# Second expert's weights fetched behind the first tile's load; last expert tiles reordered, the first group's gates taken one tile further on

**Profile.** The page is one execution under the profiler, slowest core; times in us unless marked ns, Lnnn a source line. Parts: engine busy times, 40 slices in busy tenths (PEclk is TensorE's granted clock), DMA queues, the critical chain, the costliest instruction groups (busy, mean ns, idle before and its releaser), DMA issues.

```text
span 1157.5 us, 19423 instructions
## 1 busy us (share of the span) xinstructions
PE 1100.7 (95%) x5973; PEld 904.6 (78%) x5974; DVE 915.0 (79%) x1830; ACT 586.7 (51%) x1055; POOL 256.8 (22%) x189
## 2 busy tenths in 40 slices
PE   5999899949999999999998999999999999999997
PEld 4777687738888888888876888888888888888886
DVE  6788788747888787878785996987987896986975
ACT  5776677612232323232244665655655655665663
POOL 1111110136556636745600001001000000100101
PEclk9999999959999999999999999999999999999999
DMA  8987662158676858867623002001001001000000
GB/s 198 314 213 191 193 157 56 40 212 265 207 248 227 300 191 285 278 219 276 239 80 128 1 1 72 3 1 60 14 0 46 27 0 46 27 0 1 37 1 37
DMA packets 138137, 141.45 MB, mean 122 GB/s; under 512 B 100448, under 2 KB 100448, under 8 KB 137056
## 3 DMA queue, kind: packets, MB, share of 16 engines
q0 software_dynamic: 27584, 92.48, 22.7%
q1 hardware_dynamic: 110496, 48.26, 15.4%
HBM read 117.65 MB, written 23.32 MB: 122 GB/s over the span
## 4 chain that ended last, share of the span: by engine, by line
PE 80%; DVE 11%; issue 3%; ACT 3%; DMA 2%; POOL 1%; SPq 0%; DVEq 0%; POOLq 0%; ACTq 0%
PE bank L1023 22%; PE bank L1025 22%; PE bank L1024 22%; PE bank L870 3%; PE bank L907 3%; PE bank L883 2%; PE bank L851 2%; PE bank L927 2%; DVE prob L1240 1%; PE bank L1018 1%; DMA routed_x<-xt,slot_now 1%; DVE poly L1587 1%; DVE poly L1585 1%; PE bank L1089 1%; DVE poly L1600 1%
## 5 line engine op out<-in xcount | busy, mean ns | idle before, releaser
L1478 DVE STREAM_TRANSPOSE bank<-hbuf 32x256 f32<-32x256 f32 x464 | 211.5, 456 | 61.9 <-ACT hbuf L695 55.5
L450 POOL TENSOR_TENSOR w_lo<-stage,w_hi 128x2048 fp32r<-128x2048 f32 x32 | 147.6, 4612 | 58.5 <-issue 21.4
L1023 PE MATMUL bank<-x2Th,w_hi 128*128 128x512 f32 x384 | 149.6, 390 | 1.6 <-ACT ybuf L706 1.0
L1023 PE MATMUL bank<-w_hi,gh 128*128 128x512 f32 x384 | 150.5, 392 | 0.3 <-DVE gl L1609 0.3
L1025 PE MATMUL bank<-w_hi,gl 128*128 128x512 f32 x384 | 149.5, 389 | 0.0
L1024 PE MATMUL bank<-w_lo,gh 128*128 128x512 f32 x384 | 149.4, 389 | 0.0
L1024 PE MATMUL bank<-x2Tl,w_hi 128*128 128x512 f32 x384 | 149.4, 389 | 0.0
L1025 PE MATMUL bank<-x2Th,w_lo 128*128 128x512 f32 x384 | 149.4, 389 | 0.0
L580 POOL DMA_INDIRECT out_dram<-stage,ids x24 | 27.4, 1142 | 516.2 <-ACT stage L799 498.2
L1023 PE MATMUL bank<-w_hi,hTh 128*128 x248 | 99.8, 403 | 1.6 <-issue 1.6
L1023 PE MATMUL bank<-w_hi,xTh 128*128 (+1 forms) x248 | 97.7, 394 | 2.2 <-DVE xTl L1466 1.5
(11 more groups left out here) (206 smaller groups left out, 2230.7 us busy)
## 6 DMA issues: line engine op xcount, KB each, us to landing
w_hi<-in_moe_w_dram POOLq DMA_DIRECT2D x32, 1024.0 KB, 6.6
stage<-in_moe_w_dram POOLq DMA_DIRECT2D x32, 1024.0 KB, 8.0
xg<-routed_x SPq DMA_DIRECT2D x31, 256.0 KB, 3.9
routed_y<-ybuf SPq DMA_DIRECT2D x31, 256.0 KB, 2.7
x<-routed_y SPq DMA_DIRECT2D x6, 1056.0 KB, 5.2
kraw<-in_k_dram SPq DMA_DIRECT2D x24, 256.0 KB, 4.2
qraw<-in_q_dram SPq DMA_DIRECT2D x24, 256.0 KB, 4.3
vraw<-in_v_dram SPq DMA_DIRECT2D x24, 256.0 KB, 4.0
```

The costliest lines, as they stand in the source:

```text
L450: pool.tensor_tensor(w_lo[:, at:at + CH], stage[:, c % 2, :], w_hi[:, at:at + CH].bitcast(F32), ALU.subtract).then_inc(chunk_ready, 1)
L1023: pe.matmul(dst, lhs_hi, rhs_hi, start=first, stop=False)
L1478: ins = dve.transpose(HB_ps[k][r * QD:(r + 1) * QD, :, q % 2 * QD:(q % 2 + 1) * QD], rows)
```

**Starting point.**

| what | value |
|---|---|
| median of three runs | 1159.46 us (1158.18 to 1160.2) |
| the profiled execution: time, span | 1159.18 us, 1157.5 us |
| PE busy | 1100.7 us (95%) |
| chain that ended last: PE, DVE | 80%, 11% |
| PE idle from 225 us on, longest: before the first x transpose, before L1005 | 10.3 us, 4.2 us |
| POOL idle from 250 to 600 us until a matmul freed a weight buffer (L472) | 62.6 us in 10 waits |
| granted PE clock, share of full: 244 to 250, 250 to 256, 256 to 262 us | 0.50, 0.50, 0.98 |
| DVE scaling of the first group (L1538), four instructions from 597.71 us | 1.68 us |
| load of the first group's x2 (L378) issued at | 572.93 us |
| ACT's last copy of an expert tile out of Y_ps (L706), start | 615.48 us, after an idle time of 6.66 us that ended with a store of routed_y |

**Computes.**

```python
logits = x @ w_gate                       # x: 3072 tokens x 512
expert_idx = np.argmax(logits, axis=1)
probs = softmax(logits); gate_w = probs[np.arange(N), expert_idx]
for e in range(8):
    mask = expert_idx == e
    h = np.maximum(x[mask] @ w1[e], 0.0)  # 512 -> 1024
    out[mask] = gate_w[mask, None] * (h @ w2[e])   # 1024 -> 512
...
h = x @ w_in                              # 512 -> 2048
P = a[0] + a[1] * h + a[2] * h2 + a[3] * h3
Q = 1.0 + np.abs(b[0]) * np.abs(h) + np.abs(b[1]) * h2
return (P / (Q + 1e-06)) @ w_out          # 2048 -> 512
```

**Change tried.** POOL waits, before it fetches the first two chunks of expert 1, until x of tile 0 has landed. SP issues the load of the first x2 two turns of its loop (four tiles) earlier. DVE takes the gates' shift ahead of tile MT-2 and their scaling before that tile's low parts; ACT's exponential moves along. At the end PE transposes the last hidden tile before `moe_down(MT-2)`, so the last tile gets buffers of its own for its hidden parts (hLh, hLl, over poly and quot_b) and writes its result to bank 0 instead of bank 4 (YL_ps). PE waits for the last copy out of it at the first `down` of the dense stage, no longer before the first `up`. A wait for the low parts of the tile before is added in `turn_end_h`.

```diff
@@ -161,9 +161,13 @@
         x2 = over("x2", [P, G, RW])
         x2Th = over("x2Th", [P, KB, G * P], F32R)
         x2Tl = over("x2Tl", [P, KB, G * P], F32R)
+        poly_at = free[1]
         poly = over("poly", [P, 2, G * P])
+        quot_at = free[1]
         quot_b = over("quot_b", [P, 2, G * P])
         rec_b, _ = place("rec_b", [P, 2, G * P], F32, free[1])
+        hLh, _ = place("hLh", [P, FB, P], F32R, poly_at)
+        hLl, _ = place("hLl", [P, FB, P], F32R, quot_at)
         ybuf = over("ybuf", [P, DM])
 
         free = [hi1, tail0]
@@ -187,6 +191,7 @@
         HT_ps = bank[2:4]
         HB_ps = [bank[2 + k].rearrange("p (j n) -> p j n", j=FB) for k in range(2)]
         Y_ps = bank[4]
+        YL_ps = bank[0]
         O2_ps = bank[0:4]
         pair_ps = [psum[:, (4 + 2 * r) * 512:(6 + 2 * r) * 512].rearrange("p (k n) -> p k n", k=2) for r in range(2)]
         first_ps = psum[:, 5 * 512:7 * 512].rearrange("p (k n) -> p k n", k=2)
@@ -390,12 +395,19 @@
             load_x(4, 0)
             sp.wait_ge(dest_ready, 1)
             store_y(0)
-            with sp.Fori(0, (MT - 5) // 2) as tp:
+            def pair_of_tiles(tp):
                 for r in range(2):
                     load_x(2 * tp + r + 5, (r + 1) % 2)
                     store_y(2 * tp + r + 1)
+
+            FIRST_IN = (MT - 5) // 2 - 2
+            with sp.Fori(0, FIRST_IN) as tp:
+                pair_of_tiles(tp)
+            assert 2 * FIRST_IN >= G + E - 1
             sp.wait_ge(y_out, 32 * (G + E - 1))
             load_x2(0)
+            with sp.Fori(FIRST_IN, (MT - 5) // 2) as tp:
+                pair_of_tiles(tp)
             for t in range(MT - 4, MT):
                 store_y(t)
             sp.wait_ge(y_out, 32 * MT)
@@ -535,6 +547,7 @@
                 batch(b)
             batch(B - 1, last=True)
 
+            pool.wait_ge(xg_in[0], 16)
             for c in range(2):
                 pool.wait_ge(chunk_ready, c + 3)
                 fetch(c, expert_src(1)[c], XK[c])
@@ -698,12 +711,12 @@
                 act.wait_ge(xg_ps, t + 1)
                 act.activation(xTh[:, :, :], X_ps[:, :].rearrange("p (j n) -> p j n", j=KB), ACT.Copy).then_inc(xg_hi, 1)
 
-            def moe_y(t, first=False):
+            def moe_y(t, first=False, src=Y_ps):
                 if not first:
 
                     act.wait_ge(y_out, 32 * t)
                 act.wait_ge(tile_done, t + 2)
-                act.activation(ybuf[:, :], Y_ps[:, :], ACT.Copy).then_inc(y_sb, 1)
+                act.activation(ybuf[:, :], src[:, :], ACT.Copy).then_inc(y_sb, 1)
 
             def moe_ht(t):
                 for k in range(2):
@@ -720,8 +733,12 @@
             moe_x(0)
             moe_h(0); moe_x(1); end_ht(0, hTh)
             moe_h(1); moe_x(2); moe_y(0, True); moe_ht(1)
-            with act.Fori(2, MT - 1) as t:
+            def act_tile(t):
                 moe_h(t); moe_x(t + 1); moe_y(t - 1); moe_ht(t)
+
+            with act.Fori(2, MT - 2) as t:
+                act_tile(t)
+
             def gate_exp(g):
                 act.wait_ge(g_shift, 2 * (g + 1))
                 act.activation(glog[:, :, :], glog[:, :, :], ACT.Exp).then_inc(g_exp, 1)
@@ -735,14 +752,15 @@
                 act.activation(w_hi[:, SET + c * CH:SET + (c + 1) * CH], stage[:, c % 2, :], ACT.Copy).then_inc(chunk_hi, 1)
 
             gate_exp(0)
+            act_tile(MT - 2)
             moe_h(MT - 1)
             x2_high(0, 0, first_ps)
-
+            end_ht(2, hLh)
             split_high(0)
             split_high(1)
-            moe_y(MT - 2); end_ht(2, hTh)
+            moe_y(MT - 2)
             x2_high(0, 1, first_ps)
-            moe_y(MT - 1)
+            moe_y(MT - 1, src=YL_ps)
 
             act.wait_ge(coef_ready, 1)
 
@@ -1038,15 +1056,16 @@
                                    j == 0, j == KB - 1)
                     mm.then_inc(h_ps, 1)
 
-            def moe_down(t, off, e):
+            def moe_down(t, off, e, dst=Y_ps, hi=hTh, lo=hTl):
 
                 pe.wait_ge(chunk_ready, e * 4 + 4)
                 pe.wait_ge(ht_lo, 2 * t + 2)
 
-                pe.wait_ge(y_sb, t + 1)
+                if dst is Y_ps:
+                    pe.wait_ge(y_sb, t + 1)
                 for j in range(FB):
                     at = off + SET // 2 + j * DM
-                    mm = three(Y_ps[:, :], hTh[:, j, :], hTl[:, j, :], w_hi[:, ds(at, DM)], w_lo[:, ds(at, DM)],
+                    mm = three(dst[:, :], hi[:, j, :], lo[:, j, :], w_hi[:, ds(at, DM)], w_lo[:, ds(at, DM)],
                                j == 0, j == FB - 1)
                 mm.then_inc(tile_done, 1)
 
@@ -1057,6 +1076,9 @@
                 moe_up(t + 1, off_up, e)
 
             def turn_end_h(t):
+
+                if t > 0:
+                    pe.wait_ge(ht_lo, 2 * t)
                 for n in range(2):
                     pe.wait_ge(h_sb, 2 * t + n + 1)
                     for j in range(4):
@@ -1092,10 +1114,10 @@
             off_down, off_last = weights_at(MT - 2), weights_at(MT - 1)
             e_down, e_last = expert_of(MT - 2), expert_of(MT - 1)
             turn_x2(0, 0, first_ps)
+            turn_end_h(MT - 1)
             moe_down(MT - 2, off_down, e_down)
-            turn_end_h(MT - 1)
             turn_x2(0, 1, first_ps)
-            moe_down(MT - 1, off_last, e_last)
+            moe_down(MT - 1, off_last, e_last, YL_ps, hLh, hLl)
 
             def up(g, p, halves=False):
                 n = g * PAIRS + p
@@ -1116,6 +1138,9 @@
 
             def down(g, p, again, halves=False):
                 n = g * PAIRS + p
+                if not again and p == 0:
+
+                    pe.wait_ge(y_sb, MT + 1)
                 if not again and p % 2 == 0:
                     pe.wait_ge(out_ready, p // 2 + 1)
                 pe.wait_ge(g_lo, n + 1)
@@ -1153,7 +1178,7 @@
                 if not last:
                     turn_x2(g + 1, 1, pair_ps[1])
 
-            pe.wait_ge(y_sb, MT + 1)
+            pe.wait_ge(y_sb, MT)
             pe.wait_ge(chunk_ready, 4 * (E + 1))
             group(0, False, False)
             with pe.Fori(1, NG - 1) as g:
@@ -1512,9 +1537,12 @@
             tl(dve.tensor_tensor(coef[:, 4:6], coef[:, 4:6], small[:, 0:2], ALU.max))
             dve.sem_inc(coef_ready, 1)
 
+            def dve_tile(t):
+                turn_h(t, 0); moe_x(t + 1); turn_h(t, 1); moe_ht(t)
+
             moe_x(1); end_ht(0, hTh, hTl)
-            with dve.Fori(1, MT - 1) as t:
-                turn_h(t, 0); moe_x(t + 1); turn_h(t, 1); moe_ht(t)
+            with dve.Fori(1, MT - 2) as t:
+                dve_tile(t)
 
             def gate_shift(g):
 
@@ -1558,11 +1586,13 @@
                     .then_inc(out_ready, 1)
 
             gate_shift(0)
+            turn_h(MT - 2, 0); moe_x(MT - 1); turn_h(MT - 2, 1)
             gate_scale(0)
+            moe_ht(MT - 2)
             x2_low(0, 0, first_ps)
+            end_ht(MT - 1, hLh, hLl)
             split_low(0)
             split_low(1)
-            end_ht(MT - 1, hTh, hTl)
             x2_low(0, 1, first_ps)
 
             CE = 1.0 + 1e-6
```

**After the run.** The edit saved 0.72% of the run time.

The median fell from 1159.39 us to 1150.93 us (1150.32 to 1151.38, four runs each way): ratio 0.9928, 95% interval 0.991 to 0.9945. The prediction was 1151.6 us with a range of 1148.5 to 1155.5.

A forecast was written before the change was run, and what follows sets the result against it. PE was taken to bound the kernel, busy 95% of the span, so only its idle time at the expert stage's two ends could be gained: 1159.5 - 4.0 - 3.9 = 1151.6 us, range 1148.5 to 1155.5.

The forecast's parts named there:

- The start: Expert stage's start: with the fetches behind it, x's load takes some 2.8 us, so PE starts 4.0 us earlier.
- The price at the start: Expert 1's fetches start some 6 us later; its first split moves by 1 to 3 us, absorbed by POOL's 62.6 us idle.
- the slow clock would move along with the start: Expert stage's start: the clock rises about 4 us after the dense matmuls begin, the same interval as before.
- The way to the slower side: Expert 1's split falls behind its first tile, weights lag several experts, PE waits over 7.9 us: about 1163 us; slower: 0.04.
- The end: Expert stage's end: three PE idle times, 4.5 us, nearly go, less 0.6 us of new idle time: gain 3.9 us.
- the 0.6 us of new idle time: Expert stage's end: DVE scales before tile MT-2's low parts, for which the last hidden transpose waits; 0.6 us allowed.
- One attribution: Expert stage's end: the reorder covers 1.58 us by `moe_down(MT-2)`; bank 0, wanted two products later, drops the 1.05 us.

**Why the prediction was right.**

**The main cause.** The kernel is 8.5 us faster because PE stands idle less at the two ends of the expert stage, where it had waited; its work is the same. In the profiles the span fell by 8.80 us: 3.89 us because the first x tile reaches PE 2.88 us after its load is issued instead of 6.77 us, 4.62 us at the stage's end, and 0.29 us that belong to neither. With only the fetches put behind x the kernel took 1154.79 us against 1159.38; with only the end of the stage changed it took 1152.54 us against the same.

**The start: 4.0 us foreseen, 3.9 measured.** The step was that the load of x shares the DMA engines with 2 MB of weights and would take about 2.8 us without them. PE began 2.88 us after the issue, and the load itself took 2.7 us instead of 6.6. Eight traces bear on it: in the two with the fetches started about 3 us before x, PE began 6.77 and 6.97 us after the issue; in six without that overlap 2.72 to 2.88 us. It did not matter on which side the fetches lay: with them sent 19 us ahead of x, PE began 2.77 us after the issue. The Trainium skill, page "DMA: Bandwidth & Descriptors", section "Queues, rings and completion order", says that each DMA engine takes turns between the queues it has work for, packet by packet; by that rule a small load beside a large one would be slowed, but not held until the large one is through. The trace agrees that x is slowed by a transfer of another queue, by 3.9 us. In the kernel before the DMA engines were busy without a break from 242.0 to 247.5 us (389 to 426 GB/s), and the 256 KB of x landed at about 249.0 us, when little was left in flight; so the small load got no quick turn there, and how the engines took their turns no run here shows.

**The price at the start: one to three us of lateness foreseen, none measured, by two shifts that cancel.** The step reasoned that fetches issued 5.6 us later would bring the first split of expert 1 (the subtraction that makes its low parts) later, and that POOL's spare time would absorb it. The split began at 256.21 us against 256.72 before. In both kernels it came only after the load of `w_hi`, which POOL issues only after the first x transpose; the prediction left that load out. It was issued 4.31 us earlier, as PE started earlier, and it took 3.80 us longer (9.66 us against 5.86 us from its issue to the split), as it now runs behind the fetches. With the fetches sent 19 us ahead of x instead, the split began at 252.61 us. So the late fetches do cost the split 3.6 us, and the earlier start of PE hides that: on this point the forecast was lucky. What was said of its harmlessness was right: no run shows PE waiting for weights. (The 0.7 us before the second up product, which the profile before puts down to w_lo, ended with the low parts of x, done at 261.44 us, 0.20 us before PE went on; the kernel after has the same 0.7 us.) That the slow clock would move along with the start held to 0.2 us: from the first x transpose to the second up product it was 12.63 us against 12.44. So close an agreement is luck as well, since the same stretch took 11.70 to 13.05 us in the eight traces.

**The way to the slower side** was that expert 1's weights fall behind and PE waits for them, for about 1163 us, a figure that was not worked out from a row. It stayed away: the first split came no later than before, and in the five profiles with the fetches behind x no wait of PE is put down to a weight buffer.

**The end: 3.9 us foreseen, 4.6 measured.** PE's three idle times there, for the scaled x2 (1.88 us), for the last tile's low parts (1.58) and for the copy out of Y_ps (1.05), went, 4.51 us in all. The term that was mis-sized is the 0.6 us of new idle time, put down for DVE's scaling ahead of tile MT-2's low parts. The low parts ran from 593.30 to 594.58 us, beside PE's x2 transposes (593.45 to 594.54 us), and PE's next transpose began at 594.64 us, after 0.10 us of idle time. The scaling (591.72 to 593.39 us) fell into time in which PE was still busy with the last up product, which ended at 593.44 us. This term explains 0.5 us of the difference between 3.9 and 4.6 us. The predicted 1151.6 us was 0.7 us high, within the 1.06 us between the kernel's shortest and longest execution.

**One attribution was right in sum and wrong in its parts.** The prediction gave 1.58 us to hiding the late low parts behind another down product, and 1.05 us to the new result bank. These do not add: ACT's last copy is held up by the stores of the tile before. It started 8.4 to 9.4 us after the copy before it in all eight traces, whatever the order on PE. With the reorder kept and only the bank put back, PE waited 2.40 us for that copy, and the way from the first x2 transpose to the dense stage took 16.95 us, no less than the 16.69 us before the change. The reorder by itself would have moved the wait to the next place; together with the bank it gave 2.75 us. The bank without the reorder was not run. The kernel with the bank put back took 1154.23 us, 3.3 us more than the full change: in the profiles 3.01 us in this stretch, and another 1.76 us behind it, where the clock had fallen.

**The gates' order gave its gain, the earlier x2 load next to none.** Putting the gates' scaling back behind the low parts brought back an idle time of 1.95 us on PE, so DVE's order gave that gain. Putting only the x2 load back to its late place changed little: 1150.46 us against 1150.93, and the load was still issued 12 us before its data was used.

**What to carry to other kernels.**

Before a small load on which an engine waits, look which bulk transfers are in flight, and move them to either side of it in time; here x reached PE some 4 us sooner on either side. When an idle time is hidden by a reorder, look for what else ends at about the same instant: a copy that is itself held up by a store can take the place of the wait; here only removing both paid. Read the gain in stretches between fixed instants when an earlier, unchanged part moves by several us from run to run.

**What the runs showed of the hardware.**

- A short idle time of PE can cost more than itself. After 2.40 us without work the granted clock was 0.60 and 0.54 in the next two stretches of 2 us, and the kernel lost another 1.76 us; after 1.95 us in another kernel it was 0.61 and 0.54, and the stretch behind was 1.34 us longer. In both the clock still stood at 1.00 while PE was idle and fell once it was at work again. After 1.88 us in the kernel before, at the place of the 1.95 us, it stayed at 1.00. The Trainium skill, page "TensorE: Matmul & The Clock Gate", section "Part 1: The HAM clock gate", says that the array's clock is halved when the engine has been idle and restored once it is busy; the drops of these two runs agree.
- How soon the clock comes back varies: from the first x transpose to the second up product, the same work took 11.70 to 13.05 us in eight traces.
- 2 MB of weights started 3 us ahead on one queue lengthened a load of 256 KB on another queue from 2.7 to 6.6 us; the same 2 MB ahead of the two loads of `w_hi` lengthened the way from their issue to the split from 5.86 to 9.66 us.
- The issue of the first x load, at the end of attention, lay between 239.40 and 243.07 us in eight traces of the same attention code. That is nearly as much as either half of this change is worth.
- Within one kernel the shorter executions are those with the higher mean granted clock. With the bank put back, 1150.32 and 1152.68 us came at 0.990, and 1154.10 to 1155.82 us at 0.984 to 0.987; with only the stage's end changed, 1151.17 to 1152.08 us came at 0.989 to 0.990, and 1152.99 to 1155.07 us at 0.986.
